# Attention with an MLP behind it: products with v moved to later steps, and the reciprocal of a pair moved into the next pair

### What is the reference?

```python
def _attn_ref(q, k, v, f):                      # 4 x 8 heads, S = 576, D = 64
    scores = (1.0 / np.sqrt(D)) * np.matmul(q, k.transpose(0, 1, 3, 2))
    cum = np.cumsum(np.log(np.clip(f, 0.0001, 1.0)), axis=-1)
    scores = np.where(causal, -1e9, scores + cum[:, :, :, None] - cum[:, :, None, :])
    attn = np.exp(scores - np.max(scores, axis=-1, keepdims=True))
    attn = attn / (np.sum(attn, axis=-1, keepdims=True) + 1e-09)
    return np.matmul(attn, v)

def reference(...):                             # x: 2304 tokens x 512
    x = attention, heads side by side
    h = x @ w_in; x = np.maximum(0.01 * h, h) @ w_out          # 512 -> 2048 -> 512
    h = x @ w2_in; solu = h * softmax(h)                       # 512 -> 1024
    return (layernorm(solu) * g_ln) @ w2_out                   # 1024 -> 512
```

### What does the change do?

Three engines get another order of the same instructions. On TensorE the products of half 0 go from the fourth step of their own head to the first step of the next one, behind the turn; those of half 1 go from the second and third step of the next head, ahead of the turns, to the third and fourth, behind them. On ScalarE and VectorE `copy_low` and `combine` follow. On VectorE the reciprocal of a pair goes from the pair's last step, ahead of `combine` and `lower`, to the third step of the next pair, behind `lower`. SyncE's program is as it was.

```diff
 # ScalarE, pair()
-                    if k == 5:
+                    if k == QB + 0:
                         copy_low(hp, 0, 0)
-                    if k == 8:
+                    if k == QB + 3:
                         copy_low(hp, 0, 1)
 # VectorE, pair()
                     if i == 3:
                         add_eps(hp, hh)
-                    if k == STEPS - 1:
-                        reciprocal(hp)
-
+
+                    if k == 0 and not first:
+                        combine(hp - 1, 0, 1)
                     if k == 1 and not first:
                         combine(hp - 1, 1, 0)
-                    if k == 4 and not first:
+                    if k == QB + 0 and not first:
                         combine(hp - 1, 1, 1)
-                    if k == 6:
+                    if k == QB + 1:
                         combine(hp, 0, 0)
-                    if k == 9:
-                        combine(hp, 0, 1)
                     lower(hp, k)
+                    if k == 2 and not first:
+                        reciprocal(hp - 1)
...
             pair(PAIRS - 1, False, True)
+            reciprocal(PAIRS - 1)
+            combine(PAIRS - 1, 0, 1)
             combine(PAIRS - 1, 1, 0)
 # TensorE
-            LATE_HALF = ((), (0, 1, 2), (3, 4), (), ())
-            EARLY_HALF = ((), (), (), (0, 1), ())
+            EARLY_KEYS = -(-PV_COLS[0][1] // P)
+            EARLY_STEP = 0
+            LATE_HALF = ((), (), (0, 1, 2), (3, 4), ())
...
+            def early_half(hp, k, first):
+
+                if k % QB == EARLY_STEP:
+                    for j in range(EARLY_KEYS):
+                        if k >= QB:
+                            weigh(hp, 0, 0, j)
+                        elif not first:
+                            weigh(hp - 1, 1, 0, j)
+
...
-                    if k % QB in (1, 2):
-                        late_half(hp, k, first)
                     turn(hp, k, first)
-                    for j in EARLY_HALF[k % QB]:
-                        weigh(hp, k // QB, 0, j)
+                    early_half(hp, k, first)
+                    late_half(hp, k, first)
...
             pair(PAIRS - 1, False, True)
+            for j in range(EARLY_KEYS):
+                weigh(PAIRS - 1, 1, 0, j)
             hidden(0, 0, 1, True)
```

### What does the profiler show before the change?

One profiled execution on the slowest core, in us unless ns is written; L12 is line 12 of the kernel. 1 busy time (PEld: TensorE's weight loads), 2 busy tenths in 40 slices (PEclk: granted clock), 3 DMA queues, 4 the chain that ended last, 5 costly groups with the idle time before them and its releaser, 6 DMA issues.

```text
span 829.3 us, 14809 instructions
## 1 busy us (share of the span) xinstructions
PE 797.5 (96%) x4652; PEld 733.5 (88%) x4652; DVE 535.4 (65%) x1224; ACT 372.5 (45%) x853; POOL 290.4 (35%) x304
## 2 busy tenths in 40 slices
PE   6898999999899999999999999999999999999998
PEld 4777878787799999999999999999998888888886
DVE  6788888888879853443443344344446888888872
ACT  6788888888811211111111111111115566666643
POOL 5888889899765310010010002000455311111100
PEclk9999999999999999999999999999999999999999
DMA  6756656565354210010010021000130333333341
GB/s 174 172 136 169 160 163 175 151 164 146 104 165 143 72 29 1 1 39 1 1 39 1 1 37 28 0 1 1 39 140 29 124 115 136 137 127 134 127 140 51
DMA packets 63852, 74.06 MB, mean 89 GB/s; under 512 B 25856, under 2 KB 46976, under 8 KB 63808
## 3 DMA queue, kind: packets, MB, share of 16 engines
q1 hardware_dynamic: 63808, 73.48, 30.9%
HBM read 59.61 MB, written 13.84 MB: 89 GB/s over the span
## 4 chain that ended last, share of the span: by engine, by line
PE 88%; DVE 4%; issue 3%; POOL 2%; DMA 1%; SPq 1%; ACT 1%; DVEq 1%; POOLq 0%
PE bank L1144 23%; PE bank L1200 16%; PE bank L1241 11%; PE bank L1263 8%; PE bank L1204 8%; PE bank L1126 7%; PE bank L1103 5%; PE bank L1266 4%; PE bank L1090 3%; PE bank L1086 3%; DVE ptl L882 2%; PE bank L1089 1%; POOL w2outl L635 1%; DMA dec<-cum_scratch 1%; DMA ident<-in_ident_in 0%
## 5 line engine op out<-in xcount | busy, mean ns | idle before, releaser
L731 ACT ACTIVATE slope_h<-bank 128x384 f32<-128x384 f32 x96 | 47.2, 492 | 316.7 <-PE bank L1144 276.8
L966 DVE TENSOR_TENSOR g<-bank,slope_h 128x384 f32<-128x384 f32 x96 | 53.4, 556 | 188.5 <-ACT slope_h L731 188.5
L1200 PE MATMUL bank<-gh,wouth 128*128 128x384 f32 x384 | 128.5, 335 | 0.4 <-DVE xT L978 0.3
L1144 PE MATMUL bank<-xh,winh 128*128 128x384 f32 x384 | 128.5, 335 | 0.0
L1200 PE MATMUL bank<-gh,woutl 128*128 128x384 f32 x384 | 128.3, 334 | 0.0
L1144 PE MATMUL bank<-xl,winh 128*128 128x384 f32 x384 | 128.3, 334 | 0.0
L1144 PE MATMUL bank<-xh,winl 128*128 128x384 f32 x384 | 128.3, 334 | 0.0
L673 ACT ACTIVATE sc<-sc,negmax 128x128 f32<-128x128 f32 (+4 forms) x160 | 95.8, 599 | 18.1 <-DVE negmax L876 18.0
L882 DVE TENSOR_TENSOR ptl<-bank,pth 128x128 fp32r<-128x128 f32 (+4 forms) x160 | 78.0, 488 | 29.5 <-ACT pth L682 28.8
L564 POOL TENSOR_TENSOR xT<-xT,xl 128x384 f32<-128x384 f32 x20 | 21.7, 1114 | 209.4 <-DMA xl<-rinv_scratch 209.4
L876 DVE CUSTOM_DVE_ANT_0 sc<-bank,dec 128x128 f32<-128x128 f32 (+4 forms) x160 | 85.6, 535 | 6.2 <-PE bank L1090 3.4
(11 more groups left out here) (111 smaller groups left out, 1709.1 us busy)
## 6 DMA issues: line engine op xcount, KB each, us to landing
qk_raw<-in_qkT SPq DMA_DIRECT2D x64, 288.0 KB, 4.1
dec<-cum_scratch SPq DMA_DIRECT2D x31, 288.0 KB, 3.5
y_scratch<-yq SPq DMA_DIRECT2D x17, 512.0 KB, 2.6
yT<-y_scratch SPq DMA_DIRECT2D x68, 128.0 KB, 2.6
win_raw<-in_w_in SPq DMA_DIRECT2D x24, 256.0 KB, 2.9
wout_raw<-in_w_out SPq DMA_DIRECT2D x18, 256.0 KB, 2.6
out_x<-o_t SPq DMA_DIRECT2D x18, 256.0 KB, 2.9
v_raw<-in_v SPq DMA_DIRECT2D x32, 128.0 KB, 3.0
```

What stands on the lines that cost most here:

```text
L1144: last = mm(o, w[:, n, k, :], x[:, k, :], start=(m == 0), stop=(m == len(passes) - 1))
L1200: mm(bank[:, 4 + k, 0:CH], w[:, n, P * k:P * k + P], gh[n % 2][:], start=(n == 0 and w is wouth), stop=False)
```

### What were the times without the change?

| what | before |
|---|---|
| median of 3 runs | 831.84 us |
| the profiled execution, its time and its span | 831.16 us, 829.3 us |
| TensorE busy (matmul) | 797.5 us, 96% |
| VectorE, ScalarE, GpSimd busy | 535.4, 372.5, 290.4 us |
| chain that ended last, by engine | PE 88%, DVE 4%, issue 3%, POOL 2% |
| attention from 125 to 260 us: PE, DVE, ACT, POOL busy | 125.67, 114.42, 94.52, 109.72 of 135 us |

### What happened to the run time?

The kernel now needs 8.9% more time.

| what | before | after |
|---|---|---|
| median | 831.87 us | 908.05 us (898.52 to 910.51) |
| ratio to before, 95% interval | 1 | 1.0887 (1.0844 to 1.093) |
| profiled execution, its span | 831.16 us, 829.3 us | 910.51 us, 908.7 us |
| first product of the MLP on TensorE starts at | 226.1 us | 302.7 us |
| TensorE's granted clock, mean | 1.0 | 0.936 |

A forecast was written before the change was run, and what follows sets the result against it. TensorE was taken as busiest in the attention stage, with VectorE stopping for a late decay row: 3.3 us less 1.6 returned is 1.7 us a pair, 24 us over fourteen pairs, giving 855.5 us, between 840 and 872.

The forecast's parts named there:

- the direction: Whole kernel: slower at chance 0.86, against 0.10 faster and 0.04 within 0.2%.
- the size: Attention stage: a net loss of 1.7 us a pair, 24 us, for a time of 855.5 us.
- The stop: VectorE in the attention stage: the decay row comes 3.3 us late in fourteen pairs, 46 us in all.
- the landing: Decay row's load, issued by SyncE: lands 3.5 us after issue, so at 133.3 after the change.
- What each pair gets back: TensorE, attention stage: 1.2 us from two holes and some 0.4 us from running ahead, 1.6 us off each 3.3 us stop.
- the two holes: TensorE's second-half products with v wait for each head's last `lower`: about 0.6 us a head; the change should close most.

### Why the direction was right and the size was wrong

**The cause.** The reciprocal of a pair moved to the third step of the next pair, and the store of its result stands in SyncE's queue ahead of the decay row's load, which the same pair needs in its seventh step. The load goes out too late and VectorE stops for the row in 14 pairs. With the store moved behind that load, and nothing else changed, the kernel took 830.75 us instead of 908.05 us; with the reciprocal alone put back it took 833.58 us. The loss splits into about 49 us for the stops and 27 us for TensorE's half clock behind them: with TensorE kept busy through the stop, its clock stayed full and the kernel took 881.14 us.

**The stop: right.** The forecast had put together, from the durations of the kernel before, that the row would come 3.3 us late in 14 pairs, 46 us in all. VectorE waited 45.0 us for it, 14 times, 3.2 us on the average. That the two agree so closely is in part luck, as the paragraph on the landing shows.

**What each pair gets back: wrong, and the first step that failed.** The forecast took 1.6 us a pair off again: "Each gets back the two holes (1.2 us) and some 0.4 us because TensorE has run ahead during the stop". The holes are TensorE's two waits in a pair, some 0.6 us each, in which its products with v wait for VectorE's last `lower` of a head; for the 0.4 us the forecast gave no row. The holes were not to be had. With the moved products alone, without the late reciprocal, the kernel took 833.58 us, no change that can be measured (ratio 0.9996 to 1.0034): between 100 and 220 us TensorE's products with v no longer waited, and its turns in the next step waited 10.5 us, where the products had waited 10.4 us before. The hole was where TensorE met work that VectorE and ScalarE had not finished; moving the instruction that met it moved the hole. The forecast read a wait as belonging to the instruction that it was shown at. What sets the pace of a pair, 13.35 us with either order, was not isolated. No engine was far ahead: the row of 125 to 260 us in the table before takes in some 34 us of the MLP, and between 100 and 220 us TensorE, ScalarE, GpSimd and VectorE were busy for 109.6, 105.6, 103.9 and 102.4 of 120 us. With TensorE kept at full clock by added products, a pair lost 49 / 14 = 3.5 us net, where VectorE's wait was 53.8 / 14 = 3.8 us: 0.3 us came back, not 1.6 (0.6 us if the 45.3 us up to the MLP's first product are taken).

**The landing: mis-sized, and hidden by a second miss.** The forecast let the late load land in 3.5 us, the median before. After the change the median is 4.8 us, and in one pair read from the trace `decay` starts 5.05 us after the load was issued. The held-up loads go out together once the store is through: between 146.97 and 154 us SyncE issued nothing but loads, back to back, and the DMA share stood near 1.0 while VectorE waited (0.97, 1.03 and 1.10 in the windows of one us from 151 to 154 us). That the crowding lengthens the landing is argued from these rows; no run isolated it. It did not lengthen VectorE's wait in the changed kernel, because VectorE also came later to the `decay` that needs the row: in the same pair 5.5 us pass from the reciprocal to the end of its work ahead of that `decay` (144.60 to 150.13 us), where the forecast's rows had 3.6 us (126.39 to 129.99). With TensorE's clock kept full it is 4.65 us in one pair (130.16 to 134.81), and the wait was 3.8 us on the average instead of 3.2. Two misses of 1.6 and 1.9 us nearly cancelled.

**The clock: not in the sum at all.** The forecast priced a stop by its length. But around the end of each stop the granted clock fell to 0.5, its 1.2 GHz level; behind a hole of 2.78 us it stood there for some ten us, and a turn of four blocks took 1.09 us instead of 0.60. With products that nobody reads in the holes, the clock stayed at 1.0 and the kernel took 881.14 us instead of 908.05 us, although VectorE's wait was longer. The half clock made TensorE busy for 51 us more, and 26.9 us of that show in the time. The Trainium skill, "TensorE: Matmul & The Clock Gate", section "HAM oscillation — how this bites in real kernels", describes a loop of this kind, in which waits for DMA send the clock down and the work behind them runs cold. This case's trace agrees in that, with a mean clock of 0.936 and 26.9 us; here TensorE waits for VectorE, which waits for the DMA, and its holes of 2.0 to 3.7 us are mostly shorter than the waits of about 3 to 5 us in the Trainium skill's example.

**The sum, as measured.** 3.5 us a pair for the stop and 1.9 us (26.9 / 14) for the clock make 5.4 us in 14 pairs, 76 us. The forecast had 1.7 us a pair, 24 us. The direction stands on the same chain of events as forecast; the size is out by the return that hardly came and by the clock.

### What carries over to other kernels?

An engine that takes its work in order carries a dependence from each entry to all that stand behind it: before a result is moved later, look for the loads that queue behind its store, and when they are needed. A wait shown at an instruction says where two engines meet, not that this instruction costs the time; move it, and see whether the wait turns up at the next one. And a hole in TensorE is priced by its length and by the half clock that may follow it.

### What did the runs show of the hardware?

- Each of the 14 stops, with holes of 2.0 to 3.7 us in TensorE, was followed by half clock. In seven the clock was down when TensorE resumed, in the other seven it fell 0.4 to 2.1 us later, with TensorE at work again. Price here: 26.9 us over 14 stops. 24 products of 192 columns that nobody reads, 2.82 us, in each stop kept the clock at 1.0 and made the kernel 3% faster than without them.
- The stretches at half clock differ in length: from 3.4 to 10.2 us, 116 us in all. The one shown lasted 10.2 us (134.5 to 144.7 us), although TensorE was busy for 9.7 us of it; the next one lasted 6.8 us (154.9 to 161.8 us). Over 60 to 140 us the mean clock of the changed kernel was 0.76, over 140 to 220 us 0.81 to 0.83.
- The kernels with the reciprocal put back and with SyncE's order changed both had a mean clock of 0.96 between 15 and 60 us and 1.0 elsewhere in the attention stage: one stretch of 3.4 us at half clock in each (41.0 to 44.4 and 22.2 to 25.7 us). It can have taken (1.0 - 0.96) x 45 = 1.8 us of full-clock work. It is not peculiar to them: of 19 executions of the kernel before, 13 had a mean clock of 0.994 to 0.999. Its cause was not looked for.
